# Handing the routed experts' output to the dense block: gathers that wait by token tile, the last output on ScalarE, gathers and z work in turns

**Trace summary.** The page is one execution under the profiler, slowest core; times in us unless marked ns, Lnnn a source line. Parts: engine busy times, 40 slices in busy tenths (PEclk is TensorE's granted clock), DMA queues, the critical chain, the costliest instruction groups (busy, mean ns, idle before and its releaser), DMA issues.

```text
span 606.1 us, 9969 instructions
## 1 busy us (share of the span) xinstructions
PE 538.3 (89%) x2808; PEld 281.3 (46%) x2809; DVE 351.0 (58%) x739; ACT 232.4 (38%) x218; POOL 267.6 (44%) x243
## 2 busy tenths in 40 slices
PE   6999994689996959999999999989957659999997
PEld 5988883334442424444444444434423224444443
DVE  2777766536452625556656647455424847879760
ACT  0335552002007632423413603538102546566653
POOL 1387840645558743524516506554135522222121
PEclk8999995799997989999999999999987879999999
DMA  8888974299989898795786776963538755444443
GB/s 305 335 307 296 353 272 165 68 215 245 240 187 256 235 165 199 197 263 121 224 241 163 208 202 156 233 165 83 113 105 187 199 110 92 100 99 98 105 92 82
DMA packets 150119, 113.34 MB, mean 187 GB/s; under 512 B 130960, under 2 KB 131088, under 8 KB 145488
## 3 DMA queue, kind: packets, MB, share of 16 engines
q1 hardware_dynamic: 138192, 57.12, 41.7%
q10 hardware_dynamic: 7344, 40.98, 20.2%
q0 software_dynamic: 4560, 14.95, 8.9%
HBM read 65.83 MB, written 15.47 MB: 134 GB/s over the span
## 4 chain that ended last, share of the span: by engine, by line
PE 53%; DMA 23%; DVE 9%; issue 7%; POOL 5%; SPq 2%; ACT 1%; DVEq 0%; ACTq 0%; POOLq 0%
PE bank L1069 24%; PE bank L1061 24%; DMA work<-work 7%; DMA rows<-x_by_tile,slot_tok 7%; DMA rows<-expert_out,posi 4%; PE bank L1025 2%; PE bank L1022 2%; DMA rows<-qkv 2%; DVE work L695 2%; POOL rows L617 2%; DMA raw<-weights 1%; POOL raw L592 1%; POOL rows L638 1%; DVE hun L715 1%; DVE work L845 1%
## 5 line engine op out<-in xcount | busy, mean ns | idle before, releaser
L592 POOL TENSOR_TENSOR raw<-raw,whi 128x512 f32<-128x512 f32 x144 | 166.2, 1188 | 135.7 <-ACT whi L403 131.4
L1069 PE MATMUL bank<-whi,work 128*128 (+1 forms) x640 | 154.4, 385 | 19.3 <-DMA work<-work 11.5
L403 ACT ACTIVATE whi<-raw 128x2048 f16<-128x2048 f32 x36 | 68.0, 1906 | 148.7 <-PE bank L1061 103.1
L1061 PE MATMUL bank<-whi,work 128*128 x448 | 103.3, 384 | 8.3 <-ACT wlo L409 4.9
L1069 PEld LDWEIGHTS bank<-whi,work 128*128 128x128 f16 x640 | 62.7, 99 | 98.9 <-DMA work<-work 12.2
L409 ACT ACTIVATE wlo<-raw 128x2048 f16<-128x2048 f32 x36 | 68.5, 1904 | 68.4 <-POOL raw L592 68.4
L1069 PE MATMUL bank<-wlo,work 128*128 (+1 forms) x320 | 75.6, 379 | 0.0
L1061 PEld LDWEIGHTS bank<-whi,work 128*128 128x128 f16 x448 | 44.3, 99 | 63.6 <-issue 14.0
L839 DVE TENSOR_SCALAR_CACHE_REDUCE bank<-bank 128x1024 f32<-128x1024 f32 x28 | 34.5, 1232 | 58.3 <-PE bank L1061 57.5
L827 DVE TENSOR_SCALAR work<-work 128x512 f16<-128x512 f16 (+1 forms) x57 | 31.6, 554 | 61.0 <-DMA work<-work 54.4
L652 POOL TENSOR_TENSOR raw<-work,raw 128x512 f16<-128x512 f32 x24 | 29.1, 1235 | 83.8 <-ACT raw L535 81.0
(11 more groups left out here) (128 smaller groups left out, 567.0 us busy)
## 6 DMA issues: line engine op xcount, KB each, us to landing
raw<-weights ACTq DMA_DIRECT2D x36, 1024.0 KB, 5.7
rows<-qkv SPq DMA_DIRECT2D x24, 512.0 KB, 8.0
expert_out<-work SPq DMA_DIRECT2D x28, 256.0 KB, 2.2
x_by_tile<-work ACTq DMA_DIRECT2D x12, 256.0 KB, 5.7
out<-work SPq DMA_DIRECT2D x12, 256.0 KB, 2.0
expert_out<-rows SPq DMA_DIRECT2D x1, 1792.0 KB, 16.1
work<-work SPq DMA_TRANSPOSE x56, 3.2
rows<-x_by_tile,slot_tok POOLq DMA_INDIRECT x33, 4.4
```

Source lines behind the costliest of these rows:

```text
L403: nc.scalar.activation(whi[:, at:at + WC], raw[:, j, :], ACT.Copy).then_inc(hi_done, 1)
L592: last = nc.gpsimd.tensor_tensor(part, part, whi[:, at + n:at + n + 512], ALU.subtract)
L1061: last = M(bank_q[:, a * 512:(a + 1) * 512], part[:, k, :], w[:, bass.ds(at + (k * F + a * 512), 512)], start=start and k == 0, stop=stop ...
L1069: last = M(into, part[:, k, :], w[:, bass.ds(at + (WHALF + k * DM), DM)], start=start and k == 0, stop=stop and k == KF - 1)
```

**Starting point.**

| what | us |
|---|---|
| median of three runs | 616.01 |
| the profiled execution's own time | 607.95 |
| its span, first to last instruction | 606.1 |

**Task.**

```python
def _moe_ref(x, w_gate, w_noise, noise, w1, w2):      # x 1536 x 512, 8 experts, d_ff 1024
    ...
    top2 = np.argpartition(-noisy_logits, 2, axis=1)[:, :2]
    ...
    for e in range(E):
        for k in range(2):
            mask = top2[:, k] == e
            h = np.maximum(x[mask] @ w1[e], 0.0)
            out[mask] += top2_w[mask, k, None] * (h @ w2[e])
    return out

def _moe2_ref(x, w_in, w_out, g_ln):                  # 512 -> 1024 -> 512
    h = x @ w_in
    e = np.exp(h - np.max(h, axis=-1, keepdims=True))
    sm = e / (np.sum(e, axis=-1, keepdims=True) + 1e-09)
    solu = h * sm
    mu = np.mean(solu, axis=-1, keepdims=True)
    var = np.mean((solu - mu) ** 2, axis=-1, keepdims=True)
    ln = (solu - mu) / np.sqrt(var + 1e-06) * g_ln
    return ln @ w_out
```

**Patch.** VectorE computes for the first three token tiles how many tiles of the last expert their rows can lie in (`pair_needs`: the first tile of the last expert, plus one, two or three, and at most the number of tiles in use). GpSimd waits for that many stores ahead of the pair gathers of token tiles 0, 1 and 2, and for all stores ahead of those of tiles 3 to 11. From token tile 4 on, its gathers alternate with the low part of z of an earlier token tile. The scaling of the last output tile out of PSUM, and the issue of its store, move from VectorE and the SyncE queue to ScalarE and its queue. For token tile 0, VectorE makes the high part of x2 itself. The PSUM banks of `up2` for even and odd token tiles are swapped (`sbank`). The wait of TensorE for all outputs and the 30 matmuls that kept it busy there go away.

```diff
@@ -209,6 +211,7 @@
         hbank = [bank[:, 0:2, :].rearrange("p a n -> p (a n)"), bank[:, 6:8, :].rearrange("p a n -> p (a n)")]
+        sbank = [hbank[1], hbank[0]]
         obank = bank[:, 5, :]
...
@@ -345,8 +348,6 @@
                     store_o(t)
-            store_o(used)
-
             def turn_x2(T, q, reused):
...
@@ -501,6 +502,12 @@
 
+            used = used_tiles(act)
+            act.wait_ge(o_done, used)
+            act.wait_ge(o_stored, used * 16)
+            nc.scalar.activation(o_sb, obank, ACT.Copy, scale=hun[:, bass.ds(used - 1, 1)]).then_inc(o_copied, 1)
+            act.wait_ge(o_copied, used + 1)
+            act.dma_start(od[bass.ds((used - 1) * P, P), :], o_sb).then_inc(o_stored, 16)
 
...
@@ -559,9 +566,9 @@
 
-            for q in range(2):
-                hi_of_x2(q, q, None)
             third_of_x2(0, 1)
+            hi_of_x2(1, 1, None)
+            act.wait_ge(o_stored, used * 16 + 16)
             act_step(0, 0, True, True, False, False)
...
@@ -630,20 +637,20 @@
 
-            pool.wait_ge(o_stored, used_tiles(pool) * 16 + 16)
-            pool.sem_inc(outputs_kept, 1)
-            for t in range(TOP * NT + 2):
-                if t < TOP * NT:
-                    T, k = t // 2, t % 2
-                    pool.indirect_dma_start(
-                        out=rows[:, t, :], out_offset=None, in_=od[:, :],
-                        in_offset=bass.IndirectOffsetOnAxis(ap=posi[:, k * NT + T:k * NT + T + 1], axis=0),
-                    ).then_inc(pair_landed[t % 4], 16)
-                if t >= 2:
-                    pool.wait_ge(pair_landed[(t - 2) % 4], 16 * ((t - 2) // 4 + 1))
-                    pool.sem_inc(pairs_gathered, 1)
-
-            for T in range(NT):
+            used = used_tiles(pool)
+
+            def gather(t):
+                T, k = t // TOP, t % TOP
+                pool.indirect_dma_start(
+                    out=rows[:, t, :], out_offset=None, in_=od[:, :],
+                    in_offset=bass.IndirectOffsetOnAxis(ap=posi[:, k * NT + T:k * NT + T + 1], axis=0),
+                ).then_inc(pair_landed[t % 4], 16)
+
+            def announce(t):
+                pool.wait_ge(pair_landed[t % 4], 16 * (t // 4 + 1))
+                pool.sem_inc(pairs_gathered, 1)
+
+            def low_of_z(T):
                 q = T % 2
...
@@ -652,6 +659,28 @@
                 last.then_inc(z_low, 1)
+
+            for T in range(EARLY):
+                need = pool.value_load(pair_needs[0:1, T:T + 1], min_val=1, max_val=SLOTS)
+                pool.wait_ge(o_stored, need * 16 + 16)
+                pool.sem_inc(waits_over, 1)
+                for k in range(TOP):
+                    gather(TOP * T + k)
+                for k in range(TOP):
+                    announce(TOP * T + k)
+            pool.wait_ge(o_stored, used * 16 + 16)
+            pool.sem_inc(waits_over, 1)
+            for T in range(EARLY, NT):
+                for k in range(TOP):
+                    gather(TOP * T + k)
+                    if T > EARLY:
+                        announce(TOP * T + k - 2)
+                if T > EARLY:
+                    low_of_z(T - EARLY - 1)
+            for k in range(TOP):
+                announce(TOP * (NT - 1) + k)
+            for T in range(NT - EARLY - 1, NT):
+                low_of_z(T)
 
...
@@ -811,6 +840,9 @@
             own(V.tensor_copy(expert_end[:, :], ends))
+            needs = small[:, 17, 0:EARLY]
+            own(V.tensor_scalar(needs, iota_s[:, 1:EARLY + 1], starts[:, E - 1:E], ends[:, E - 1:E], ALU.add, ALU.min))
+            own(V.tensor_copy(pair_needs[:, :], needs))
             V.tensor_scalar(tile_off[:, :], tile_e[:, :], 1, 13, ALU.bitwise_and, ALU.logical_shift_left
...
@@ -863,7 +895,6 @@
                     expert_step(t, 0, turns(t), 0, turns(t - 1), 0, turns(t + 1))
-            copy_o(used)
 
...
@@ -940,9 +971,13 @@
 
-            for q in range(2):
-                combine(q, q)
-                low_of_x2(q, q)
+            dve.wait_ge(w_ready, 4 * NW)
+            combine(0, 0)
+            dve.wait_ge(x2_range, 1)
+            V.tensor_scalar(x2row[0][:, 0:DM], x2[:, 0, :], st(0, 5), None, ALU.mult).then_inc(x2_hi, 1)
+            low_of_x2(0, 0)
+            combine(1, 1)
+            low_of_x2(1, 1)
             solu_step(0, 0, False, True)
...
@@ -903,7 +934,7 @@
                 dve.wait_ge(s_done, T + 1)
-                own(V.tensor_reduce(st(q, 3), hbank[q], AX, ALU.max, negate=True))
+                own(V.tensor_reduce(st(q, 3), sbank[q], AX, ALU.max, negate=True))
                 V.tensor_tensor(st(q, 1), st(q, 3), unscale[:, bass.ds(T, 1)], ALU.mult).then_inc(bias_done, 1)
...
@@ -1119,10 +1154,10 @@
                     pe.wait_ge(u_done, T - 1)
-                first_product(x2parts[q][0], whi, hbank[q], 0, start=True)
-                first_product(x2parts[q][1], whi, hbank[q], 0)
+                first_product(x2parts[q][0], whi, sbank[q], 0, start=True)
+                first_product(x2parts[q][1], whi, sbank[q], 0)
                 pe.wait_ge(x2_third, T + 1)
-                first_product(x2parts[q][2], wlo, hbank[q], 0, stop=True).then_inc(s_done, 1)
+                first_product(x2parts[q][2], wlo, sbank[q], 0, stop=True).then_inc(s_done, 1)
 
...
@@ -1136,8 +1171,6 @@
 
-            pe.wait_ge(outputs_kept, 1)
-            keep_warm(WARM3, bank[:, 2, :], c16)
             up2(0, 0, 1, False)
```

More of the change, by code:

```diff
@@ L40 @@
 NW = E + 1
+EARLY = 3
 WC = 2048
@@ L45 @@
 TINY = 2.0 ** -60
-WARM0, WARM1, WARM2, WARM3 = 16, 20, 28, 30
+WARM0, WARM1, WARM2 = 16, 20, 28
 EXPMASK = 0x7F800000
@@ L156, in retention_moe_solu @@
         expert_end = sb("expert_end", [P, E], I32)
+        pair_needs = sb("pair_needs", [P, EARLY], I32)
         def c(name):
@@ L235, in retention_moe_solu @@
         h_high, h_low = sem("h_high"), sem("h_low")
-        o_done, o_copied, o_stored, outputs_kept = sem("o_done"), sem("o_copied"), sem("o_stored"), sem("outputs_kept")
+        o_done, o_copied, o_stored = sem("o_done"), sem("o_copied"), sem("o_stored")
         pair_landed, pairs_gathered = [sem(f"pair_landed{n}") for n in range(4)], sem("pairs_gathered")
@@ L520, in exp_of @@
                     act.wait_ge(z_low, T - 1)
-                nc.scalar.activation(u_sb[:, q, :], hbank[q], ACT.Exp, bias=stat[:, q, 1:2], scale=unscale[:, bass.ds(T, 1)],
+                nc.scalar.activation(u_sb[:, q, :], sbank[q], ACT.Exp, bias=stat[:, q, 1:2], scale=unscale[:, bass.ds(T, 1)],
                                      accum_out=stat[:, q, 2:3]).then_inc(exp_done, 1)
@@ L916, in solu_step @@
                 u = u_sb[:, q, :]
-                V.tensor_tensor(u, u, hbank[q], ALU.mult).then_inc(u_done, 1)
+                V.tensor_tensor(u, u, sbank[q], ALU.mult).then_inc(u_done, 1)
                 own.wait()
```

**After the run.** The edit saved 3.6% of the run time.

| | before | after |
|---|---|---|
| median of four runs, us | 619.77 (609.44 to 626.38) | 591.36 (586.39 to 599.69) |
| ratio, with 95% interval | | 0.9635 (0.9563 to 0.9707) |
| span of the profiled execution, us | 606.1 | 597.9 |

One execution of the kernel before, of 626.38 us, has joined the three ahead, so its median is now 619.77 us. The ratio compares the fast executions of both kernels alone, so it is not the quotient of the two medians (0.954), and the profiled execution after, of 599.69 us, is a slow one.

A forecast was written before the change was run, and what follows sets the result against it. TensorE was taken to bound the kernel from about 496 us, so an earlier dense block counts. Earlier first gathers and alternated z work give up to 25 us, less 4: net 21 of 616, hence 595 us, range 585 to 604.

The forecast's parts named there:

- TensorE is full once the block runs, so only the seam counts: Dense block: from about 496 us up2 and down2 run back to back on TensorE, 10.4 us a token tile.
- First product of token tile 0 some 14 us sooner: Start of dense block: up2 of tile 0 at about 444 us instead of 457.77, some 14 us sooner.
- VectorE is free at that time: Before up2 of tile 0: VectorE free at 436.3 us; combine, high and low part take 4 us, a transpose 3.5.
- Two early tiles, not three: Gathers: tile 0 at about 427 us, tile 1 after the store issued at 435.35, tile 2 only with the rest.
- Token tile 1's first product at 9.7 us: Dense block, after up2 of tile 0: tile 1 was to follow at about 451 us.
- The z of tile 0 at about 20 us, its second product at 25, the wait for the low part gone: Dense block, tile 0: z at 461 us, down2 at 466; alternating gathers and z work removes down2's 6.67 us wait.
- Up to 25 us less, minus 4 for collisions and clock: Fourth up2 ends at about 476 us instead of 501.1, up to 25 us less; 4 us off, net 21.
- The second term: 4 us taken off: gathers of tile 2 onwards collide with transposes, and the clock may stay low in the gap.
- The two gains: Seam: up2 of tile 0 some 14 us sooner, and down2's 6.67 us wait for z's low part gone.
- the wait of 6.67 us: down2 of tile 0 waits 6.67 us for GpSimd's low part of z, which comes after all 24 gathers, at 486.49.

The follow-up runs named there:

- the second trace: Changed kernel run again without edits, as yardstick for the follow-up runs: fourth up2 ends 41.2 us after the experts' last down, ratio 0.9635 (0.9536 to 0.9733).

**Why the prediction was right.**

The prediction was 595 us, about 21 us less, in a range of 585 to 604. Measured were 591.36 against 619.77 us, with a ratio of 0.9635 (0.9563 to 0.9707). In the traces the seam, the stretch between the experts' last product and the fourth first-product of the dense block, is 18.7 to 20.0 us shorter. Of the 616 us that the prediction started from, the ratio's interval is 18.0 to 26.9 us, so the seam can be all of the gain; a few us elsewhere are not excluded.

**The main cause.** The dense block fills TensorE sooner, because its first rows are gathered before the experts are done, and because GpSimd prepares the low part of z (the operand of the second product) between gathers and not behind all 24 of them. The time went out of the seam: 59.9 us before, 39.9 and 41.2 after, with 104.4 to 105.1 us behind it in every kernel profiled. It takes both parts of the change. With the wait of the first gathers for all stores put back the stretch was 54.8 us, with the z work put back behind all gathers 54.3 us, with both put back 66.4 us.

**Two bounds, and each part lifts one.** "Early gathers" are here those that wait for the stores of their own rows only, and "turns" means that gathers and z work alternate on GpSimd. Where GpSimd does its z work after all gathers, the fourth first-product ends 18.4 to 19.5 us after the last gather is issued, in all four such kernels, however early the first one started. Where gathers and z work alternate, it ends 36.9 to 39.9 us after the first first-product starts, in the other four profiles. The turns swap the first bound for the second; the early gathers then move the second by 13.0 to 13.6 us (first first-product at 3.0 and 2.4 us instead of 16.0 with the turns alone). Without the turns the early gathers help too, but by taking two pairs off the list behind the last store (last gather at 35.8 us instead of 47.2 us after the last product).

**Step by step.**

- *TensorE is full once the block runs, so only the seam counts.* Right: what follows the fourth first-product took 104.9 us before and 105.1 after.
- *First product of token tile 0 some 14 us sooner, about 2.7 us after the experts' last product instead of 16.5.* Right: 3.0 and 2.4 us. What the prediction only said in passing, that VectorE is free at that time, hangs on the move of the last output to ScalarE: with the output put back on VectorE, its combine waited 6.74 us behind a copy of 0.75 us, the first product started at 8.7 us and the stretch took 48.6 us, with a ratio of 0.973. So that small part carries 7.4 to 8.7 us of the seam, some of it through a lower granted clock (0.80 instead of 0.91), and the prediction gave it no term. Once the two large parts were gone it was worth nothing that showed: 60.6 us with it, 59.9 before the change.
- *Two early tiles, not three.* Right: the third pair waited 5.52 us for the last store.
- *Token tile 1's first product at 9.7 us.* A little off: 11.2 and 12.3 us, and the two traces differ in the reason. In the first, VectorE could take up the pair of tile 1 only 3.5 us after the experts' last product, when it had landed, and the transpose of its x2 took 3.6 us from issue to landing. In the second it took up the pair at 1.3 us, and the transpose took 6.9 us. The prediction had 3.5 us for a transpose, which is what tile 0 took before the change (3.4 us); tile 1 took 6.1 us even then.
- *The z of tile 0 at about 20 us, its second product at 25, the wait for the low part gone.* Right for z (20.5 us for its low part) and for the wait. The second product began at 27.3 and 27.4 us, because the third first-product, ahead of it on TensorE, waited 3.88 us (2.97 in the second trace) for its x2 and then took 5.31 us (5.23) for 16 matmuls that take 3.62 at full clock.
- *Up to 25 us less, minus 4 for collisions and clock.* The total was close: 18.7 to 20.0 us, where the sum said 21. The second term was somewhat small: the steps without it end the fourth first-product at 34.7 us, the traces at 39.9 and 41.2, so what came on top was 5.2 to 6.5 us.
- *The two gains are told as one after the other, 14 us and then the wait of 6.67 us.* This step missed, though their total held. Alone against the kernel before, the early gathers are worth 5.5 us and the turns 5.1, not 14 and 7: the early start by itself turned into a longer wait, 16.85 us of TensorE for the same low part. And the change carries a cost that the prediction overlooked: its first three pairs are issued and waited out one by one. With both parts undone and this order kept the stretch is 66.4 us; with the order of before as well it is 60.6 us. The early gathers put two of these three waits ahead of the last store. With the turns alone all three lie behind it, and the seventh gather goes out 21.4 us after the last product instead of 13.6; how much of the stretch that costs there was not measured. Against the 66.4 us the early gathers bring 12.1 us, the turns 11.6 and both 25.2 to 26.5, which is nearly a plain sum.

GpSimd works its list in the order in which it stands: in the kernel with the z work put back behind the gathers, a high part ready at 462.73 us had to wait for its low part until 483.58 us, when the last gather had landed. By the Trainium skill, "PSUM — Partial Sum Buffer", section "Engine vs sequencer instructions", the queues of ScalarE, VectorE and GpSimd are strict FIFO; the trace agrees with that.

**What to carry to other kernels.**

When work is started earlier at the head of a pipeline, look for the next thing that still waits for the old list: here 14 us of earlier start were worth 5.5 us until the engine that serves two consumers took them in turns. An engine that must do one last small copy for the stage behind can hold up the stage ahead by far more than the copy (here 5.7 to 6.3 us for one of 0.75 us), so give it to an engine that has nothing else to do then. And when requests are waited out one by one, count what that costs if they are not early after all.

**What was not expected of the hardware.**

- **The same gap, another clock.** With gaps of 2.96 and 2.36 us ahead of it, the first pass of tile 0 (16 matmuls) took 5.30 us in both traces of the changed kernel; in the kernel with the z work put back, with a gap of 2.76 us, it took 3.61 us, the full speed. The granted clock was 0.50 from 456.90 to 458.90 us in the first trace of the changed kernel, and stayed at 1.00 up to 452.15 us, past that first pass, in the other kernel. What TensorE did before was the same in kind (22 small matmuls, then the last second product), but the pause between these two was 1.40 and 1.20 us in the changed kernel and 0.50 us in the other. Whether that pause makes the difference of 1.7 us stays open.
- **Most of the scatter between executions comes with the stage of the token gathers.** In eight profiles the experts' last product ended between 437.7 and 452.9 us, and behind the fourth first-product it was 104.4 to 105.1 us every time. The windows view of the changed kernel (first trace) and of the kernel with the output on VectorE, columns as above:

```profile
150.00:200.00 50.00, 37.49 (x166) 16.43 (x164) 20.30 (x32) 9.55 (x5) 28.46 (x28) 0.90 0.92 191
200.00:250.00 50.00, 41.72 (x183) 18.14 (x181) 23.78 (x40) 21.19 (x12) 23.97 (x22) 0.93 0.94 199
```

```profile
150.00:200.00 50.00, 47.44 (x213) 21.10 (x212) 26.19 (x43) 15.43 (x9) 31.71 (x31) 0.97 0.93 233
200.00:250.00 50.00, 47.63 (x221) 21.42 (x220) 28.48 (x47) 24.50 (x13) 31.08 (x28) 1.00 0.87 229
```

With the DMA engines as busy (0.92 to 0.94 against 0.93 and 0.87) the changed kernel moved 191 and 199 GB/s instead of 233 and 229, and TensorE did 85 fewer matmuls in these 100 us (349 against 434). These two are the ends of the range. Over all eight profiles the end of the last product follows that count: 349, 356 and 367 matmuls go with 452.9, 450.1 and 447.2 us, 389 to 394 with 439.6 to 444.2 us, and 434 with 437.7 us. Why the same transfers move more slowly in some executions was not tried.
